# The order in which three engines take attention in the steady blocks of a fused attention and MLP kernel

**Trace summary.** One profiled execution on the slowest core, in us unless ns is written; L12 is line 12 of the kernel. 1 busy time (PEld: TensorE's weight loads), 2 busy tenths in 40 slices (PEclk: granted clock), 3 DMA queues, 4 the chain that ended last, 5 costly groups with the idle time before them and its releaser, 6 DMA issues.

```text
span 491.7 us, 10850 instructions
## 1 busy us (share of the span) xinstructions
PE 478.7 (97%) x4380; PEld 429.9 (87%) x4380; DVE 237.5 (48%) x495; ACT 201.6 (41%) x434; POOL 112.5 (23%) x188
## 2 busy tenths in 40 slices
PE   8688999999999999999999999999999999999997
PEld 7578898989989988999889889898998898999995
DVE  4847888454653644544635345435355253222220
ACT  3668476654633424525514444244355151211111
POOL 4788714323203303023022022022020110000000
PEclk9979999999999999999999999999999999999999
DMA  7994075133330230530300301101112000100001
GB/s 260 296 367 138 1 257 170 49 88 95 112 110 18 91 109 1 173 105 6 109 24 33 122 1 55 58 1 57 67 55 57 23 0 2 65 0 1 0 1 64
DMA packets 23729, 39.89 MB, mean 81 GB/s; under 512 B 2688, under 2 KB 12160, under 8 KB 23680
## 3 DMA queue, kind: packets, MB, share of 16 engines
q1 hardware_dynamic: 23680, 39.21, 25.1%
HBM read 34.48 MB, written 4.72 MB: 80 GB/s over the span
## 4 chain that ended last, share of the span: by engine, by line
PE 91%; DMA 3%; SPq 2%; DVE 1%; issue 1%; ACT 1%; POOL 1%; DVEq 0%; POOLq 0%
PE banks L731 40%; PE banks L716 39%; PE banks L666 2%; PE banks L647 2%; PE banks L586 2%; DMA v_win<-in_v_win 2%; PE banks L685 2%; PE banks L619 1%; PE banks L629 1%; PE banks L601 1%; SPq L334 1%; DMA w_out_raw<-in_w_out 1%; ACT w_in_high L1130 1%; POOL prob_pool L482 0%; POOL prob L474 0%
## 5 line engine op out<-in xcount | busy, mean ns | idle before, releaser
L716 PE MATMUL banks<-x_high,w_in_high 128*128 128x384 f32 x384 | 130.7, 340 | 1.8 <-DVE g_low L948 1.5
L946 DVE CAST g_high<-banks 128x384 fp32r<-128x384 f32 x96 | 53.3, 555 | 162.7 <-PE banks L731 121.3
L716 PE MATMUL banks<-x_high,w_in_low 128*128 128x384 f32 x384 | 129.4, 337 | 0.0
L716 PE MATMUL banks<-x_low,w_in_high 128*128 128x384 f32 x384 | 128.8, 335 | 0.0
L1139 ACT ACTIVATE banks<-banks 128x384 f32<-128x384 f32 x96 | 45.4, 476 | 194.2 <-PE banks L716 194.0
L731 PE MATMUL banks<-w_out_high,g_high 128*128 128x512 f32 x288 | 115.1, 400 | 0.0
L731 PE MATMUL banks<-w_out_high,g_low 128*128 128x512 f32 x288 | 113.4, 394 | 0.0
L731 PE MATMUL banks<-w_out_low,g_high 128*128 128x512 f32 x288 | 113.1, 393 | 0.0
L474 POOL TENSOR_TENSOR prob<-prob,small 128x432 f32<-128x432 f32 x24 | 22.7, 944 | 253.7 <-DVE small L907 253.7
L716 PEld LDWEIGHTS banks<-x_high,w_in_high 128*128 128x128 f32 x384 | 72.1, 188 | 5.9 <-DVE g_low L948 2.2
L716 PEld LDWEIGHTS banks<-x_low,w_in_high 128*128 128x128 f32 x384 | 72.1, 188 | 2.8
(11 more groups left out here) (72 smaller groups left out, 489.3 us busy)
## 6 DMA issues: line engine op xcount, KB each, us to landing
v_win<-in_v_win SPq DMA_DIRECT2D x24, 256.0 KB, 3.3
v_in<-in_v SPq DMA_DIRECT2D x32, 168.0 KB, 4.3
k_t<-in_k SPq DMA_DIRECT2D x16, 290.0 KB, 3.7
q_t<-in_q SPq DMA_DIRECT2D x24, 192.0 KB, 3.9
out<-stage SPq DMA_DIRECT2D x17, 256.0 KB, 2.1
k_win<-in_k_win SPq DMA_DIRECT2D x20, 216.0 KB, 4.0
w_out_raw<-in_w_out SPq DMA_DIRECT2D x16, 256.0 KB, 5.0
w_in_raw<-in_w_in SPq DMA_DIRECT2D x16, 256.0 KB, 10.0
```

The lines of the kernel that those rows point to most:

```text
L716: last = nc.tensor.matmul(hidden[:, g % HB, 0:TB], w, x[:, k, cols], start=(k == 0 and i == 0), stop=(k == KT - 1 and i == 2))
L946: nc.vector.tensor_copy(g_high[:, g % GB], x).then_inc(g_rounded, 1)
```

**Starting point.**

| | before |
|---|---|
| median of 3 runs | 492.3 us (491.0 to 493.58) |
| span of the profiled execution | 491.7 us |
| TensorE matmuls busy | 478.7 us (97%) |
| VectorE busy | 237.5 us (48%) |
| ScalarE busy | 201.6 us (41%) |
| GpSimd busy | 112.5 us (23%) |
| chain that ended last: TensorE's share | 91% |
| mean granted TensorE clock | 0.993 |

**Reference program.**

```python
def sm_attn(qq, kk, vv):                       # on q, k, v averaged over 4 tokens
    s = scale * np.matmul(qq, kk.transpose(0, 1, 3, 2))
    s = s - np.max(s, axis=-1, keepdims=True)
    a = np.exp(s)
    a = a / (np.sum(a, axis=-1, keepdims=True) + 1e-09)
    return np.matmul(a, vv)
out_up = np.repeat(sm_attn(q_d, k_d, v_d), 4, axis=2)
mask = np.abs(pos[:, None] - pos[None, :]) < 4  # the band
scores = np.where(mask, scale * np.matmul(q, k.transpose(0, 1, 3, 2)), -1000000000.0)
...                                             # softmax of scores: attn
attn_out = out_up + np.matmul(attn, v)
x = attn_out.transpose(0, 2, 1, 3).reshape(B * S, H * D)
h = x @ w_in
sp = np.where(h > 20.0, h, np.log1p(np.exp(np.minimum(h, 20.0))))
g = h * np.tanh(sp)                             # mish
return (g @ w_out).astype(np.float32)
```

**Change tried.** The steady blocks (all but the first) now step through half slots on VectorE, ScalarE and GpSimd, where they stepped through slots. The exps of a unit stand one half slot after its burst, the inverses two. On VectorE the split of g of an even half slot comes last in it, and in the half slot of a burst the order is combine, maxima, split of x. On ScalarE the rounding of x comes ahead of the next mish, and so do the exps. TensorE's and the DMA queue's streams are not changed.

```diff
--- before.py
+++ after.py
@@ -56,7 +56,6 @@
 GB = 3
 EARLY_OUT = 3
 SOONER = 3
-TO_EXPS = 3
 TO_TURNS = 6
 
 EXP_TABLES = "natural_log_exp_and_others"
@@ -92,7 +91,8 @@
 
 SCORES_AT = {half_slot(n): n for n in range(2 * HP + 1, UNITS)}
 OUTPUTS_AT = {half_slot(n + 1): n for n in range(2 * HP, UNITS)}
-EXPS_AT = {(half_slot(n) + TO_EXPS) // 2: n for n in range(2 * HP, UNITS)}
+EXPS_AT = {max(half_slot(n) + 1, 2 * FT): n for n in range(2 * HP, UNITS)}
+INVERSES_AT = {max(half_slot(n) + 2, 2 * FT): n for n in range(2 * HP, UNITS)}
 TURNS_AT = {half_slot(n) + TO_TURNS: n for n in range(2 * HP, UNITS)}
 
 
@@ -538,15 +538,14 @@
                 pool_q(8)
                 normalize_band(7)
                 normalize_pooled(7)
-                for g in range(FT, FT * BLOCKS):
-                    if g in EXPS_AT:
-                        normalize_band(EXPS_AT[g])
-                        normalize_pooled(EXPS_AT[g])
-                    for h in (2 * g, 2 * g + 1):
-                        if h in TURNS_AT and TURNS_AT[h] + 1 < UNITS:
-                            pool_q(TURNS_AT[h] + 1)
-                        if h in OUTPUTS_AT and OUTPUTS_AT[h] < PAIRS:
-                            pool_v(OUTPUTS_AT[h])
+                for h in range(2 * FT, 2 * FT * BLOCKS):
+                    if h in INVERSES_AT:
+                        normalize_band(INVERSES_AT[h])
+                        normalize_pooled(INVERSES_AT[h])
+                    if h in TURNS_AT and TURNS_AT[h] + 1 < UNITS:
+                        pool_q(TURNS_AT[h] + 1)
+                    if h in OUTPUTS_AT and OUTPUTS_AT[h] < PAIRS:
+                        pool_v(OUTPUTS_AT[h])
 
             @block.tensor
             def _(pe):
@@ -1044,22 +1043,21 @@
                 split_x(7)
                 band_maxima(8)
                 pooled_maxima(8)
-                for g in range(FT, FT * BLOCKS):
-                    if g in EXPS_AT:
-                        band_inverses(EXPS_AT[g])
-                        pooled_inverses(EXPS_AT[g])
-                    for h in (2 * g, 2 * g + 1):
-                        if h in OUTPUTS_AT:
-                            combine(OUTPUTS_AT[h])
-                    split_g(g)
-                    for h in (2 * g, 2 * g + 1):
-                        if h in OUTPUTS_AT:
-                            split_x(OUTPUTS_AT[h])
-                        if h in SCORES_AT:
-                            band_maxima(SCORES_AT[h])
-                            pooled_maxima(SCORES_AT[h])
-                        if h in TURNS_AT and TURNS_AT[h] < PAIRS:
-                            pool_k(TURNS_AT[h])
+                for h in range(2 * FT, 2 * FT * BLOCKS):
+                    if h in INVERSES_AT:
+                        band_inverses(INVERSES_AT[h])
+                        pooled_inverses(INVERSES_AT[h])
+                    if h in OUTPUTS_AT:
+                        combine(OUTPUTS_AT[h])
+                    if h in SCORES_AT:
+                        band_maxima(SCORES_AT[h])
+                        pooled_maxima(SCORES_AT[h])
+                    if h in OUTPUTS_AT:
+                        split_x(OUTPUTS_AT[h])
+                    if h in TURNS_AT and TURNS_AT[h] < PAIRS:
+                        pool_k(TURNS_AT[h])
+                    if h % 2 == 0:
+                        split_g(h // 2)
 
             @block.scalar
             def _(act):
@@ -1257,28 +1255,22 @@
                 mish(15)
                 upsample(7)
                 round_x(7)
-                for g in range(FT, FT * BLOCKS):
-                    if g in EXPS_AT:
+                for h in range(2 * FT, 2 * FT * BLOCKS):
+                    if h in EXPS_AT:
                         act.preload_act_table_set(EXP_TABLES)
-                        band_exp(EXPS_AT[g])
-                        pooled_exp(EXPS_AT[g])
+                        band_exp(EXPS_AT[h])
+                        pooled_exp(EXPS_AT[h])
                         act.preload_act_table_set(MISH_TABLES)
-                    if 2 * g in TURNS_AT:
-                        copy_band(TURNS_AT[2 * g])
-                        copy_pooled(TURNS_AT[2 * g])
-                    if 2 * g in OUTPUTS_AT:
-                        upsample(OUTPUTS_AT[2 * g])
-                    mish(g)
-                    if 2 * g in OUTPUTS_AT:
-                        round_x(OUTPUTS_AT[2 * g])
-                    if 2 * g + 1 in TURNS_AT:
-                        copy_band(TURNS_AT[2 * g + 1])
-                        copy_pooled(TURNS_AT[2 * g + 1])
-                    if 2 * g + 1 in OUTPUTS_AT:
-                        upsample(OUTPUTS_AT[2 * g + 1])
-                        round_x(OUTPUTS_AT[2 * g + 1])
-                    if g % FT == 1:
-                        copy_out(g // FT - 1)
+                    if h in TURNS_AT:
+                        copy_band(TURNS_AT[h])
+                        copy_pooled(TURNS_AT[h])
+                    if h in OUTPUTS_AT:
+                        upsample(OUTPUTS_AT[h])
+                        round_x(OUTPUTS_AT[h])
+                    if h % 2 == 0:
+                        mish(h // 2)
+                    if h % (2 * FT) == 3:
+                        copy_out(h // (2 * FT) - 1)
                 copy_out(BLOCKS - 1)
```

**After the run.** New time over old: 1.0648, so slower.

| | before | after |
|---|---|---|
| median | 491.97 us (491.0 to 493.58, 4 runs) | 524.01 us (521.75 to 527.58, 4 runs) |
| ratio to before | | 1.0648, 95% interval 1.06 to 1.0695 |
| span of the profiled execution | 491.7 us | 525.8 us |
| TensorE matmuls busy | 478.7 us (97%) | 489.0 us (93%) |
| chain that ended last: TensorE's share | 91% | 65% |

The account below looks back on a forecast made before the run. The prediction took TensorE, 97% busy, to set the time. Four stalls of 2.9 us, 11.6 us in all, with nothing gained elsewhere, came on top of the time before (median 491.97 us): 504 us expected, between 497 and 509.

Parts of the forecast that it names:

- the late store: Before the upsampling, ScalarE's last copy of the old accumulators waits for it; five waits, 12.6 us, four in blocks with attention.

**Why the prediction was wrong.**

The direction and the mechanism of the first bursts were right, the size was wrong: 504 us forecast, 497 to 509 as the range, 524.0 us measured.

- *TensorE sets the time, and the others' order counts only where it waits for a buffer.* Right. The 12 new waits of TensorE in the steady blocks and the clock that falls after some of them add up to 31.8 us, where the stretch with those blocks took 31.1 us more than before.
- *After the first burst of a block (a burst is the attention's work of TensorE between two products of the MLP) mish waits for the exps, which the late store makes late: four stalls of 2.9 us, 11.6 us.* Right: 3.01, 3.19, 3.31 and 1.61 us, 11.1 us. With a third staging buffer, which takes the wait for the store away, they were 0.47 us each and the kernel took 509.96 us. That the sum came so close is in part luck: three of the waits were longer than 2.9 us, and the fourth was short because its store held ScalarE for 1.65 us only.
- *In the other bursts nothing delays ScalarE, and the same chain (split, combine, rounding, maxima, exps, table load, mish, split) ends about 2 us before it is needed, so they cost nothing.* This step failed, and it is the main cause of the miss. The change puts the split of g of the burst's slot ahead of combine on VectorE. That split waits for one of three g buffers, which only the second product behind the burst frees: 4.18 us of waiting, and combine starts 3.4 us after the upsampling where it had started 0.28 us after it. The chain was computed as though the split could run at once, which holds after a block's first burst only. The delay uses up the 2 us and more, and TensorE stood idle eight times for 1.48 us or more, 12.2 us in all, where nothing was forecast. With a fourth g buffer and nothing else changed those eight waits were gone and the kernel took 507.22 us, 16.8 us less. In that kernel the chain ended 1.3 us before it was needed, so without the wait for a buffer the step would have come out, with a little less to spare than the 2 us.
- *A stall costs its length and nothing behind it.* Too little. The sum had no term for the clock, which fell to 1.2 GHz after three of the long waits and cost 5.1 us in the profiled execution. The start after a stall also loses 0.11 us on the next matmul (0.28 us between two starts for 0.17 us), 1.3 us for 12 stalls. The Trainium skill, "TensorE: Matmul & The Clock Gate", section "What's actually happening", says that the throttled state is the default and activity releases it; the rows agree, with full clock through all steady blocks before the change and 0.57 in the 4 us after a wait of 3.19 us.
- *Nothing is gained, as TensorE has no wait in the steady blocks that the change could remove.* Right: with the whole order kept and both waits taken away (a fourth g buffer, a third staging buffer for the output) the kernel still took 496.04 us against 492.08 us before, so the earlier exps brought nothing.

The main cause of the measured outcome, 32 us more: mish of the slot after a burst stands behind the exps on ScalarE, these stand behind the rounding of x, which needs combine, and combine stands behind a split of g on VectorE that waits 4.18 us for TensorE's own second product. Neither half does it alone. With VectorE's order alone the kernel took 493.1 us (492.6 us before, a difference within the spread of the runs), with the exps ahead of mish and the split of g behind combine 504.4 us, with both 524.0 us. Taking the two waits away (a fourth g buffer, a third staging buffer) while keeping the whole order gave 496.0 us. After a block's first burst the upsampling's wait for a store does what the wait for a g buffer does after the second and third.

**What to carry to other kernels.**

When operations change places in the stream of an in-order engine, write down every wait of the one moved ahead, waits for free buffers too, and ask when the other engine clears them; work that lacked nothing then stands behind that wait. Slack is spent jointly: the split ahead of combine alone added 0.5 us here, which is within the noise, and the exps ahead of mish 12 us with the split behind combine; together they added 32 us. Work on which the bottleneck engine waits (mish, the split that frees its bank) belongs ahead of a long chain with other waits in it, however idle its engine looks.

**What was not expected of the hardware.**

The clock of TensorE did not follow from the length of a wait alone. It fell after waits of 3.01, 3.19 and 3.31 us in the kernel after, of 3.01 and 2.81 us with four g buffers, and of 2.15 and 2.43 us with the split of g behind combine. It fell after one of 1.83 us with three staging buffers, but not after one of 3.10 us with four g buffers, nor after one of 1.84 us in the kernel after; after waits of 1.48 us it stayed up. What decides between them the runs do not show. A fall costs about 1.7 us each time, as much as one of the shorter waits, and the four executions of the kernel after differ in it (mean granted clock 0.981 to 0.990).

A switch of ScalarE's table took 1.28 us, and the next activation began 0.01 us after the load (load at 220.34, mish at 221.63 us). The Trainium skill, "ScalarE: Activation LUTs", section "What ACT_TABLE_LOAD costs", gives 1283 ns for the load and the trace agrees; it adds some 1380 ns of drain to each switch, of which these rows have none, and for this kernel the rows decide.
